# Issuing the first up product of the next MLP group ahead of the last down product of a group

## The chip, the cores and the metric

One NeuronCore of a Trainium2 chip runs the whole program. The metric is the device time of one execution in microseconds, as the median of several runs; smaller is better. PE is the matmul engine, DVE the vector engine, ACT the scalar engine, POOL the general one, SP the engine that issues most transfers.

## The reference

Attention with a window and a few global keys makes x of 1536 tokens by 512. A dense MLP follows, then a layer of eight experts with one expert per token:

```python
x = attention(q, k, v)                       # 1536 x 512
h = x @ w_in                                 # 1536 x 2048
g = np.maximum(h, 0.0) + alpha * np.minimum(h, 0.0)
x2 = g @ w_out                               # 1536 x 512
logits = x2 @ w_gate + modality_bias[modality_id]
e_idx = np.argmax(logits, axis=1)
out[mask] = gate_w[mask, None] * (np.maximum(x2[mask] @ w1[e], 0.0) @ w2[e])
```

## The kernel before

The kernel is written by hand engine by engine; each engine's program is a list in the order of the code, and semaphores tie them. There is no scheduler: where a line stands is where its instructions stand in the engine's queue. The change is in PE's program for the MLP.

The MLP takes the 1536 tokens in four groups of 384 (GT = 3 tiles of 128 tokens, NG = 4). The hidden width of 2048 is cut into FC = 16 blocks of 128. For block j of group g:

- `up(g, j, ...)` makes the up product: for each of four chunks of the input width, `thrice` issues three matmuls of 384 columns (lines 1242 to 1244: high part by high part, high by low, low by high, which together give the precision of float32). That is 12 matmuls, into `banks[j % 2]`. It first waits on `hT_ready` for the block that had that bank before (line 1250).
- DVE's `hidden` (lines 863 to 868) reads the bank, applies the activation (865, 866) and splits the result in a high and a low part, `h_h` and `h_l` (867, 868), in one of two buffers; the last step signals `hT_ready`. It waits on `h_ready` (the up product is done) and on `hT_used` (the down product that used the buffer is done).
- `down(j)` waits on `hT_ready` (line 1287), and adds the block's share to three accumulators of 128 tokens by 512, `wide[0]` (two) and `wide[1]` (one): 9 matmuls of 512 columns. The last signals `hT_used`.

`nxt(j)` is the up product of the same group. Inside a group the order on PE is up(j+1), down(j); before the change a group other than the first opens with up(0), up(1), down(0), and every group ends with up(15), down(14), down(15). Between some of the down products of a group stand short pieces of work for the group before: transposes of its rows (`turn_row`), its `logits`, and `count_experts`.

After a group's last down product ACT copies the accumulators to `x2row` (lines 564 and 565, the second for the third accumulator) and signals `x2_copied` with each copy; SP then stores the rows. PE waits on `x2_copied` (line 1301) ahead of down(0) of the next group, since that overwrites the accumulators.

Group 0 is written out, groups 1 and 2 are two turns of a loop over a register g (`pe.Fori(1, NG - 1)`, line 1362 is its branch), and group 3 is written out again. In the loop, addresses into `x_hl` and the values waited for depend on g, and PE's sequencer computes them; they are listed as ISA or REGISTER_ALU in the order of instructions and as FUSED_REGOPS or ALU_OP of PEldq in the trace.

```python
nxt = lambda j: up(g, j, order0[j] if first else j, banks[j % 2], first)
if not first:
    nxt(0)
for j in range(FC):
    if j + 1 < FC and not (first and j < 2 * AHEAD - 1):
        nxt(j + 1)
    if j == 0:
        pe.wait_ge(x2_copied, 2 * g + 2)
    down(j)
```

Of the kernel before, what the change touches and what calls it, by code (L numbers as in the profile page):

```python
# [21 lines left out]
def bass_attention_moe_kernel(nc: bass.Bass, q, k, v, n_global, n_local, w_in, w_out, alpha,  # L22
# [9 lines left out]
    FC = F1 // P  # L32
# [26 lines left out]
    with ExitStack() as ctx:  # L59
# [6 lines left out]
        banks = [ctx.enter_context(nc.psum_tensor(f"bank{i}", [P, 512], F32)) for i in range(2)]  # L66
# [264 lines left out]
        def mlp_w(j, m):  # L331

            return wts[:, j, m]
# [9 lines left out]
        def low_part(i):  # L343

            return (ahead_low, i + 1) if i < PIECES else (w_low, i - PIECES + 1)
# [881 lines left out]
        def _(pe):  # L1227
            def turn(dst, srcs, signal):
                for i, src in enumerate(srcs):
                    last = pe.transpose(dst[:, i * P:(i + 1) * P], src, ident[:])  # L1230
                last.then_inc(signal, 1)
# [8 lines left out]
            def thrice(acc, lhs, rhs, start, stop):  # L1240

                pe.matmul(acc, lhs[0], rhs[0], start=start, stop=False)  # L1242
                pe.matmul(acc, lhs[0], rhs[1], start=False, stop=False)  # L1243
                return pe.matmul(acc, lhs[1], rhs[0], start=False, stop=stop)  # L1244

            def up(g, j, w, acc, first=False, cs=range(DC)):
                if 0 in cs:
                    if first:
                        pe.wait_ge(*low_part(2 * j))
                    pe.wait_ge(hT_ready, g * FC + j + 1)  # L1250
                for c in cs:
                    last = thrice(acc[:, 0:GW], [mlp_w(w, m)[:, c * P:(c + 1) * P] for m in (0, 1)],
                                  [x_hl[:, bass.ds(g // GPB * 2 * DC + m * DC + c, 1), bass.ds(g % GPB * GW, GW)
                                        ].squeeze(1) for m in range(2)], c == 0, c == DC - 1)
                if DC - 1 in cs:
                    last.then_inc(h_ready, 1)
# [24 lines left out]
            def after_attention(windowed_path):  # L1281

                def group(g, first=False, last=False):
                    def down(j):
                        if first:
                            pe.wait_ge(*low_part(2 * j + 1))
                        pe.wait_ge(hT_ready, g * FC + j + 3)
                        for a in range(GT):
                            acc = wide[0][:, a * 512:(a + 1) * 512] if a < 2 else wide[1][:, 0:512]
                            last = thrice(acc, [h[:, j % 2, a * P:(a + 1) * P] for h in (h_h, h_l)],  # L1290
                                          [mlp_w(order0[j] if first else j, m) for m in (2, 3)], j == 0, j == FC - 1)
                        last.then_inc(hT_used, 1)

                    nxt = lambda j: up(g, j, order0[j] if first else j, banks[j % 2], first)
                    if not first:
                        nxt(0)
                    for j in range(FC):
                        if j + 1 < FC and not (first and j < 2 * AHEAD - 1):
                            nxt(j + 1)
                        if j == 0:  # L1300
                            pe.wait_ge(x2_copied, 2 * g + 2)
                        down(j)
                        if first and j < AHEAD:

                            if windowed_path:
                                pe.wait_ge(att_done, BLOCKS * NP + 1 + j)
                            nxt(AHEAD + j)
                        if last:
                            if j < GT:
                                turn_row(g - 1, j)  # L1310
                            if 1 <= j <= GT:
                                logits(g - 1, j - 1)
                            if j == 5:
                                count_experts(g - 1)
                            if j == 11:
                                early_table()
                            if j == 13:
                                pe.wait_ge(x_gathered, 16)
                                turn(wide[2], [xg0[:, c * P:(c + 1) * P] for c in range(DC)], xg_turned)
                        elif not first:  # L1320
                            if j in (0, 1, 3):
                                turn_row(g - 1, (0, 1, 3).index(j))
                            if j in (2, 4, 6):
                                logits(g - 1, (2, 4, 6).index(j))
                            if j == 10:
                                count_experts(g - 1)

                def turn_row(g, a):

                    if isinstance(g, int) and g == NG - 1 and a == 1:  # L1330
                        pe.wait_ge(x2_middle, 1)
                    else:
                        pe.wait_ge(x2_copied, 2 * g + (3 if a < 2 else 4))
                    turn(wide[2][:, a % 2 * 512:a % 2 * 512 + 512], [x2row[:, a, c * P:(c + 1) * P] for c in range(DC)],
                         x2_turned)

                def logits(g, a, last_group=False):
                    pe.wait_ge(x2T_ready, g * GT + a + 1)
                    for c in range(DC):
                        last = pe.matmul(wide[1][:, 512 + a * E:512 + (a + 1) * E], x2T_last[:, a, c * P:(c + 1) * P] if last_group else x2T[:, c], wg_sb[:, c],  # L1340
                                         start=c == 0, stop=c == DC - 1)
                    last.then_inc(logits_ready, 1)

                def count_experts(g):

                    pe.wait_ge(hot_ready, g + 1)
                    hots = eh[:, bass.ds(g * GT, GT)].rearrange("p a e -> p (a e)")
                    for m, w in enumerate((tri_r, ones_r)):
                        last = pe.matmul(wide[1][:, 512 + (m + 1) * GT * E:512 + (m + 2) * GT * E], w[:], hots,
                                         start=True, stop=True)  # L1350
                    last.then_inc(ranks_ready, 1)

                def early_table():

                    pe.wait_ge(lo_ready, 1)
                    pe.wait_ge(early_made, 1)
                    for i in range(NT - GT):
                        last = pe.matmul(wide[1][:, 592:594], lo_hot[:, i], early_val[:, i], start=i == 0, stop=i == NT - GT - 1)
                    last.then_inc(early_ready, 1)

                group(0, first=True)
                with pe.Fori(1, NG - 1) as g:
                    group(g)
                group(NG - 1, last=True)
                def keep_warm(n):
                    for _ in range(n):
# [72 lines left out]
                for i in range(NT):  # L1439
                    last = pe.matmul(wide[1][:, 512:512 + 2 * NW], lo_hot[:, i], hi_val[:, i].rearrange("p m s -> p (m s)"),  # L1440
                                     start=i == 0, stop=i == NT - 1)
                last.then_inc(slots_ready, 1)
                pe.wait_ge(hi_ready, 2)
                for i in range(NT):
                    last = pe.matmul(banks[0][:, 0:NW], lo_hot[:, i].bitcast(F32), hi_gate[:, i],
                                     start=i == 0, stop=i == NT - 1)
# [88 lines left out]
            with pe.Else():  # L1535
                turn_rest()
                with pe.Fori(0, B * HP) as n:
# [5 lines left out]
                    for s in range(2 * QT):  # L1543
# [9 lines left out]
                        for u in range(QT):  # L1553
                            last = pe.matmul(banks[0][:, 0:DH], pT[:, u], vraw[:, u, i], start=u == 0, stop=u == QT - 1)
# [30 lines left out]
```

## Time and profile before

| | us |
|---|---|
| runs of the kernel before | 595.3, 595.3, 596.23 |
| median | 595.3 |
| the profiled execution's own time | 594.69 |
| its span in the profile | 592.8 |
| PE busy in the span | 580.2 |
| DVE busy in the span | 330.7 |

The span is measured inside the program, from its first to its last instruction; the profiled execution's own time holds 1.89 us more, which lie around it. A row of the timeline gives the start of an instruction and its duration in microseconds. Matmuls are pipelined: each lasts longer than the distance to the start of the next, so the pace of PE is read from start to start, and the span of its idle time in brackets is counted from the modelled end of the one before. PEld is the load of weights for the matmul that follows, PEldq the sequencer's own operations on PE. In the MLP the profiled execution has group 0 until about 168 us, the loop's two turns until about 240 and 312, and the last group until 386; the routing and the experts follow.

### The profile page before, as it was taken

What the parts mean: (1) busy time and instruction counts of PE and PEld (TensorE: products, weight loads), DVE (VectorE), ACT (ScalarE), POOL (GpSimd) and SP (SyncE); (2) the same over time, 40 slices, a digit from 0 to 9 for tenths busy, and PEclk for the clock granted to TensorE, in tenths of its full rate; (3) what the DMA queues carried; (4) which work ended last, traced back from release to release, by engine and by line L of the source; (5) the groups of instructions that cost most, each with busy time, mean ns of one, the idle gap of its engine ahead of it and who ended that gap; (6) DMA issues with size and microseconds to landing.
All of it is one profiled execution on the core that took longest, in us unless ns stands there. A gap on an engine that the chain in (4) does not pass through costs nothing.

```text
span 592.8 us, 10688 instructions
## 1 busy us (share of the span) xinstructions
PE 580.2 (98%) x3319; PEld 488.6 (82%) x3320; DVE 330.7 (56%) x846; ACT 187.0 (32%) x435; POOL 120.8 (20%) x187
## 2 busy tenths in 40 slices
PE   8999999999999999999999999999999999999995
PEld 4777777898989998899988999888778788877874
DVE  5877888787544465444554567684222279721211
ACT  4888887442010000100001005031221377521121
POOL 4444544996000000000000000001111112211110
PEclk9999999999999999999999999998999999999999
DMA  7976642562010000100001008015511169211110
GB/s 151 196 152 101 148 124 59 158 183 86 1 54 1 0 2 0 53 0 0 0 0 54 1 2 283 18 54 178 195 53 35 35 189 357 95 53 36 35 53 16
DMA packets 74544, 47.63 MB, mean 80 GB/s; under 512 B 52751, under 2 KB 60943, under 8 KB 74512
## 3 DMA queue, kind: packets, MB, share of 16 engines
q1 hardware_dynamic: 70288, 39.50, 23.8%
q0 software_dynamic: 2480, 7.34, 3.7%
q10 hardware_dynamic: 1744, 0.39, 0.3%
q8 instruction: 16, 0.26, 0.2%
q14 instruction: 16, 0.13, 0.1%
HBM read 40.93 MB, written 7.08 MB: 81 GB/s over the span
## 4 chain that ended last, share of the span: by engine, by line
PE 93%; DVE 4%; issue 2%; ACT 1%; DVEq 0%
PE wide L1242 13%; PE bank L1242 12%; PE wide L1244 12%; PE wide L1243 12%; PE bank L1244 11%; PE bank L1243 11%; PE wide L1230 9%; PE wide L1467 4%; PE bank L1492 4%; PE wide L1340 2%; PE wide L1237 1%; PE bank L1480 1%; DVE h_act L865 1%; DVE h_l L868 1%; DVE h_act L866 1%
## 5 line engine op out<-in xcount | busy, mean ns | idle before, releaser
L865 DVE TENSOR_SCALAR h_act<-bank,alpha_sb 128x384 f32<-128x384 f32 x62 | 38.3, 618 | 108.3 <-PE bank L1244 108.3
L1242 PE MATMUL bank<-x_hl,wts 128*128 (+1 forms) x248 | 85.3, 344 | 0.0
L1244 PE MATMUL bank<-x_hl,wts 128*128 (+1 forms) x248 | 83.5, 337 | 0.0
L1243 PE MATMUL bank<-x_hl,wts 128*128 (+1 forms) x248 | 83.3, 336 | 0.0
L1242 PE MATMUL wide<-wts,h_h 128*128 128x512 f32 x192 | 75.7, 394 | 2.3 <-DVE h_l L868 2.3
L1244 PE MATMUL wide<-wts,h_l 128*128 128x512 f32 x192 | 75.8, 395 | 0.0
L1243 PE MATMUL wide<-wts,h_h 128*128 128x512 f32 x192 | 75.7, 394 | 0.0
L1124 DVE TENSOR_TENSOR hg_l<-wide,hg_h 128x256 fp32r<-128x256 f32 (+1 forms) x45 | 21.7, 510 | 60.1 <-ACT hg_h L605 59.7
L1242 PE MATMUL wide<-wts,hg_h 128*128 (+1 forms) x120 | 51.8, 431 | 0.2 <-issue 0.2
L1242 PE MATMUL bank<-wts,xg_h 128*128 (+1 forms) x120 | 49.6, 414 | 0.3 <-DVE xg_l L1117 0.3
L1242 PEld LDWEIGHTS bank<-x_hl,wts 128*128 128x128 f32 x248 | 46.7, 188 | 1.7
L1243 PEld LDWEIGHTS bank<-x_hl,wts 128*128 128x128 f32 x248 | 46.6, 188 | 1.6
L1244 PE MATMUL wide<-wts,hg_l 128*128 (+1 forms) x120 | 47.6, 396 | 0.0
L756 POOL DMA_INDIRECT xg<-x_scratch,source x1 | 1.2, 1217 | 226.8 <-DVE source L1021 226.8
L1243 PE MATMUL wide<-wts,hg_h 128*128 (+1 forms) x120 | 47.3, 394 | 0.0
L1244 PE MATMUL bank<-wts,xg_l 128*128 (+1 forms) x120 | 47.1, 393 | 0.0
L1243 PE MATMUL bank<-wts,xg_h 128*128 (+1 forms) x120 | 46.9, 391 | 0.0
L1244 PEld LDWEIGHTS bank<-x_hl,wts 128*128 128x128 f32 x248 | 46.5, 188 | 0.0
L517 ACT ACTIVATE p_sc<-t_sc,neg_m 128x256 f32<-128x256 f32 x96 | 46.3, 488 | 0.0
L1242 PEld LDWEIGHTS wide<-wts,h_h 128*128 128x128 f32 x192 | 36.0, 188 | 11.4 <-DVE h_l L868 3.0
L868 DVE TENSOR_TENSOR h_l<-h_act,h_h 128x384 fp32r<-128x384 f32 x64 | 43.5, 680 | 2.2
L601 ACT ACTIVATE hrow<-bank 128x512 f32<-128x512 f32 x30 | 17.9, 598 | 82.9 <-PE bank L1244 82.1
(211 smaller groups left out, 1027.6 us busy)
## 6 DMA issues: line engine op xcount, KB each, us to landing
stage<-in_moe_w SPq DMA_DIRECT2D x32, 512.0 KB, 6.5
ring<-in_moe_w_in SPq DMA_DIRECT2D x16, 256.0 KB, 2.9
ring<-in_moe_w_out SPq DMA_DIRECT2D x16, 256.0 KB, 2.8
v_raw<-in_v SPq DMA_DIRECT2D x16, 192.0 KB, 2.8
x_scratch<-x2row SPq DMA_DIRECT2D x4, 768.0 KB, 4.0
k_raw<-in_k SPq DMA_DIRECT2D x14, 192.0 KB, 3.4
q_raw<-in_q SPq DMA_DIRECT2D x14, 192.0 KB, 3.8
v_win<-in_v SPq DMA_DIRECT2D x16, 96.0 KB, 2.6
```

Source lines behind the costliest of these rows:

```text
L517: act.activation(p_sc[:, bp, i, a, 0:w], t_sc[:, bp, i, a, 0:w], ACT.Exp, bias=neg_m[:, bp, 2 * i + a:2 * i + a + 1], scale=-1.0, accum_ou ...
L601: act.activation(hrow[:, u * 512:(u + 1) * 512], banks[u][:], ACT.Relu).then_inc(hrow_ready, 1)
L865: link(ts(h, acc, 0.0, alpha_sb[:, j:j + 1], ALU.min, ALU.mult))
L868: tt(h_l, h, h_h.bitcast(F32), ALU.subtract).then_inc(hT_ready, 1)
L1124: tt(part(hg_l), wide[0][:, c0 * P:c1 * P], part(hg_h).bitcast(F32), ALU.subtract).then_inc(hg_low, 1)
L1230: last = pe.transpose(dst[:, i * P:(i + 1) * P], src, ident[:])
L1242: pe.matmul(acc, lhs[0], rhs[0], start=start, stop=False)
L1243: pe.matmul(acc, lhs[0], rhs[1], start=False, stop=False)
L1244: return pe.matmul(acc, lhs[1], rhs[0], start=False, stop=stop)
L1340: last = pe.matmul(wide[1][:, 512 + a * E:512 + (a + 1) * E], x2T_last[:, a, c * P:(c + 1) * P] if last_group else x2T[:, c], wg_sb[:, c], ...
L1467: last_ = pe.matmul(SB[:, i, a], q_T[half, par, t * P:(t + 1) * P], keys, start=True, stop=True)
L1492: last_ = pe.matmul(OB[bp][i * DH:i * DH + DH, t % 2 * P:t % 2 * P + P], vals, p_T[:, bp, i, a * WIN + c * P:a * WIN + c * P + P], start=c ...
```

## The change

The up product of block 0 of the next group is issued ahead of the last down product of a group, and no longer at the head of its own group. It holds for groups 0, 1 and 2; the last group has no next one. All else of PE's program, and the programs of the other engines, are unchanged.

```diff
--- before.py
+++ after.py
@@ -1292,11 +1292,11 @@
                         last.then_inc(hT_used, 1)
 
                     nxt = lambda j: up(g, j, order0[j] if first else j, banks[j % 2], first)
-                    if not first:
-                        nxt(0)
                     for j in range(FC):
                         if j + 1 < FC and not (first and j < 2 * AHEAD - 1):
                             nxt(j + 1)
+                        if j == FC - 1 and not last:
+                            up(g + 1, 0, 0, banks[0])
                         if j == 0:
                             pe.wait_ge(x2_copied, 2 * g + 2)
                         down(j)
```

PE at the end of group 0, before: down(14) ends, down(15) follows, then the jump into the loop and the first up product of group 1 (`wide0` and `wide1` are the accumulators, `bank0` and `bank1` the banks of the up products).

```order
L1244 MATMUL wide1<-wts,h_l 128x512
L1242 MATMUL wide0<-wts,h_h 128x512 [waits hT_ready,w_low]
...
L1244 MATMUL wide1<-wts,h_l 128x512
L1362 UNCONDITIONAL_BRANCH
L1362 ISA
L1242 ISA [waits hT_ready]
L1242 ISA
L1242 MATMUL bank0<-x_hl,wts 128x384
```

PE at the same place, now:

```order
L1244 MATMUL wide1<-wts,h_l 128x512
L1242 MATMUL bank0<-x_hl,wts 128x384 [waits hT_ready]
...
L1244 MATMUL bank0<-x_hl,wts 128x384
L1242 MATMUL wide0<-wts,h_h 128x512 [waits hT_ready,w_low]
...
L1244 MATMUL wide1<-wts,h_l 128x512
L1362 UNCONDITIONAL_BRANCH
L1362 ISA
L1242 ISA [waits hT_ready]
L1242 ISA
L1242 MATMUL bank1<-x_hl,wts 128x384
```

The twelve matmuls into bank 0 stand between the two down products, and the loop begins with bank 1, that is with up(1).

PE at the end of a turn of the loop, before:

```order
L1244 MATMUL wide1<-wts,h_l 128x512
L1287 REGISTER_ALU
L1242 MATMUL wide0<-wts,h_h 128x512 [waits hT_ready]
...
L1244 MATMUL wide1<-wts,h_l 128x512
L1362 REGISTER_ALU
L1362 COMPARE_AND_BRANCH
```

PE at the same place, now:

```order
L1244 MATMUL wide1<-wts,h_l 128x512
L1250 ISA
L1242 ISA [waits hT_ready]
L1242 MATMUL bank0<-x_hl,wts 128x384
L1243 ISA
L1243 MATMUL bank0<-x_hl,wts 128x384
L1244 MATMUL bank0<-x_hl,wts 128x384
...
L1287 REGISTER_ALU
L1242 MATMUL wide0<-wts,h_h 128x512 [waits hT_ready]
```

The moved product brings its own operations on registers: one for the wait and two for each of its four chunks. Those at the head of the loop stay, since up(1) is now the first to use its addresses.

## Rows read from the trace of the kernel before

**Rows 1.** The page, part 1: busy time of each engine, share of the span, instructions.
```profile
PE 580.2 (98%) x3319; PEld 488.6 (82%) x3320; DVE 330.7 (56%) x846; ACT 187.0 (32%) x435; POOL 120.8 (20%) x187
```

**Rows 2.** Waits of PE, whole span: us in total, times, longest us.
```profile
PE wide L1242 <- DVE h_l L868: 2.3, 8, 0.7
```

**Rows 3.** Windows: window, its length, busy us of each engine, PE's granted clock, DMA.
```profile
166.00:238.00 72.00, 71.59 (x375) 64.55 (x374) 35.98 (x80) 3.48 (x6) 0.00 (x0) 1.00 0.03 12
...
385.00:592.00 207.00, 201.11 (x980) 161.57 (x978) 86.64 (x155) 68.37 (x105) 33.44 (x44) 0.99 0.29 99
```

**Rows 4.** Timeline, end of group 0: start us, us, engine, line, operation, [idle before].
```profile
160.89 0.56 DVE L868 TENSOR_TENSOR h_l<-h_act,h_h 128x384 fp32r<-128x384 f32 x1
...
163.18 0.39 PE L1242 MATMUL wide<-wts,h_h 128*128 128x512 f32 x1
...
163.38 0.62 DVE L865 TENSOR_SCALAR h_act<-bank,alpha_sb 128x384 f32<-128x384 f32 x1 [1.93 <-PE bank L1244]
...
165.02 0.56 DVE L868 TENSOR_TENSOR h_l<-h_act,h_h 128x384 fp32r<-128x384 f32 x1
165.03 0.40 PE L1244 MATMUL wide<-wts,h_l 128*128 128x512 f32 x1
...
165.73 0.47 PE L1242 MATMUL wide<-wts,h_h 128*128 128x512 f32 x1 [0.30 <-DVE h_l L868]
...
166.03 0.39 PE L1243 MATMUL wide<-wts,h_h 128*128 128x512 f32 x1
```

**Rows 5.** Timeline, start of group 1: up(1) ends, down(0) begins.
```profile
170.15 0.62 DVE L865 TENSOR_SCALAR h_act<-bank,alpha_sb 128x384 f32<-128x384 f32 x1 [4.56 <-PE bank L1244]
...
171.79 0.56 DVE L868 TENSOR_TENSOR h_l<-h_act,h_h 128x384 fp32r<-128x384 f32 x1
...
171.86 0.34 PE L1244 MATMUL bank<-x_hl,wts 128*128 x1
...
172.40 0.50 PE L1242 MATMUL wide<-wts,h_h 128*128 128x512 f32 x1 [0.21 <-DVE h_l L868]
...
172.74 0.39 PE L1243 MATMUL wide<-wts,h_h 128*128 128x512 f32 x1
```

**Rows 6.** Timeline, PE alone, at the two other group ends.
```profile
237.80 0.51 PE L1242 MATMUL wide<-wts,h_h 128*128 128x512 f32 x1 [0.21 <-DVE h_l L868]
...
244.53 0.50 PE L1242 MATMUL wide<-wts,h_h 128*128 128x512 f32 x1 [0.21 <-DVE h_l L868]
...
309.91 0.50 PE L1242 MATMUL wide<-wts,h_h 128*128 128x512 f32 x1 [0.20 <-DVE h_l L868]
...
316.74 0.47 PE L1242 MATMUL wide<-wts,h_h 128*128 128x512 f32 x1 [0.30 <-DVE h_l L868]
```

**Rows 7.** Timeline, ACT's copies of the accumulators and PE beside them, two group ends.
```profile
167.62 0.39 PE L1244 MATMUL wide<-wts,h_l 128*128 128x512 f32 x1
...
167.84 0.33 PE L1242 MATMUL bank<-x_hl,wts 128*128 x1
...
168.04 1.02 ACT L564 COPY x2row<-wide 128x1024 f32<-128x1024 f32 x1 [27.17 <-PE wide L1244]
...
168.95 0.59 ACT L565 COPY x2row<-wide 128x512 f32<-128x512 f32 x1
...
169.78 0.19 PEld L1242 LDWEIGHTS bank<-x_hl,wts 128*128 128x128 f32 x1
...
241.15 0.59 ACT L565 COPY x2row<-wide 128x512 f32<-128x512 f32 x1
...
241.91 0.19 PEld L1242 LDWEIGHTS bank<-x_hl,wts 128*128 128x128 f32 x1
```

**Rows 8.** Sequencer operations of three lines: count, duration ns min/median/max, first and last start.
```profile
L1242 PEldq FUSED_REGOPS  x5: 55/120/187, 166.0 to 167.4; - x5
...
L1287 PEldq ALU_OP  x1: 32/32/32, 169.6 to 169.6; - x1
...
L1362 PEldq COMPARE_BRANCH  x1: 226/226/226, 237.9 to 237.9; - x1
```

## The prediction

> **What bounds the kernel now.** I read the page first: PE is busy for 580.2 us of a span of 592.8 [rows 1], so nothing but work taken off PE, or idle time of PE closed, can move the end much. Then the waits of PE alone: in the MLP the only work that PE waits for is DVE's last step of the split of h, line 868, eight times and 2.3 us in all, the longest 0.7 [rows 2]. The windows show that PE's granted clock is 1.00 in the MLP's second group [rows 3]. Then the timeline around the end of a group, where the eight waits are to be found.
>
> Inside a group the order is up(j+1), down(j). DVE turns the up product j into h while PE does down(j-1) and up(j+1). h(14), the one that down(14) needs, is ready at 160.89 + 0.56 = 161.45, and down(14) starts at 163.18 without a gap: 1.7 us of slack [rows 4]. At a group's end the order loses one of its two covers, twice. For down(15) there is only down(14): nine matmuls, the first at 163.18 and the last at 165.03, eight steps of 0.231 us, so the next would start at 165.26; DVE begins h(15) at 163.38 and ends at 165.58; PE starts at 165.73 [rows 4]. In the next group the order is up(0), up(1), down(0), and h(0) is covered by up(1) alone: DVE runs from 170.15 to 172.35, the last matmul of up(1) starts at 171.86 and down(0) at 172.40 [rows 5]. The chain of DVE is 2.20 us long both times, each cover about 2.1, and the handoffs come on top.
>
> **What an idle moment costs.** The waits view counts idle time only from the modelled end of a matmul, and leaves out the slow restart. I price them from start to start. First place: from 165.03 to 166.03 are 1.00 us for two steps that take 0.23 each elsewhere, so 0.54 lost [rows 4]. Second place: from 171.86 to 172.74 are 0.88 for a step of 0.17 and one of 0.23, so 0.48 lost [rows 5]. The other two group ends show the same pair, with idle times of 0.21, 0.21, 0.20 and 0.30 beside 0.30 and 0.21 at the first [rows 4 to 6], so the same price. Three group ends by 1.02 are 3.06 us. The remaining two of the eight waits lie in group 0 and at the end of the last group, and the change touches neither.
>
> **The change part by part.**
>
> *up(g+1, 0) goes between down(14) and down(15).* Its twelve matmuls are moved, none is added. h(15) now has down(14) and the up product as cover, 9 x 0.231 + 12 x 0.176 = 4.2 us (an up step is 0.176: eleven of them lie between 167.84 and 169.78, where the weights for the next product are loaded beside the twelfth matmul [rows 7]) against 2.2 and a handoff of 0.15, as everywhere inside a group; the first loss goes. h(0) of the next group has down(15) and up(1), 4.2 us too; the second goes. h(1) keeps what it had, down(0) and up(2). DVE takes the h in the same order; it is idle for 4.56 us before the row at 170.15 [rows 5], so it can take h(0) 2 us earlier. Bank 0 is free, since h(14) has been made at 161.45 [rows 4]. **-3.06 us.**
>
> *down(0) now comes one up product nearer to the end of the old group.* It may overwrite the accumulators only when ACT has copied them to x2row. The copies start when down(15) is done and lie today beside up(0) and up(1); afterwards only beside up(1). The last down matmul starts at 167.62, the copies end at 168.95 + 0.59 = 169.54, and PE's sequencer passes the wait at 169.6 [rows 7, 8]. With one up product, 167.84 and twelve matmuls on, the weight load of down(0) would fall where that of up(1) falls today, at 169.78 [rows 7]: 0.24 us after the copies, and 0.17 at the second group end (241.74 and 241.91). The handoff from DVE at the first idle moment took 165.58 to 165.73, so 0.15 to the matmul. So this just fits, and is what is late next. From below: 0. From above: if the wait shows, PE pays a gap and a restart, priced like today's at about 0.5, thus 1.5 us over three. I take 0.1 in all, being nearer to the row that fits, and keep both ends. **+0.1 us.** Behind this wait on PE stand down(0), the transposes of the old rows and up(2), and behind them DVE; ACT and SP, which stores x2row, wait for nothing of it.
>
> *Address arithmetic.* In the loop over g the moved product is addressed by g + 1, so PE's sequencer computes eight addresses and a wait value once more, in each of two turns. Such an operation takes 0.055 to 0.187 us [rows 8]. Those of up(0) today run from 166.0 to 167.4, for matmuls that start from 167.84 on: the sequencer is ahead by well over a microsecond, and the new ones come behind a long unbroken stretch of matmuls, where it is at least as far ahead. Cover: down(14) in PE's queue. From below 0; from above, with the cover gone, 8 x 0.187 = 1.5 us a turn. I take 0, by the rows at 166.0.
>
> *The loop's branch* takes 0.226 us [rows 8] and stays behind down(15), as now; the queue holds down(15) then as now. 0.
>
> *Other queues.* No DMA, and nothing of DVE, ACT, POOL or SP is moved; what they do for later stages is released by PE's progress, so it comes 3 us earlier with it.
>
> Sum: -3.06 + 0.1 = -2.96. The profiled execution took 594.69 us, which gives 591.7; it lies 0.6 under the median of 595.3, and from the median the forecast is **592.3 us**.
>
> **A rule against the count.** The granted clock stands at 1.00 in the second group, with both kinds of idle moment in it [rows 3]; so full speed, 2.4 GHz, is already there, and the idle moments cost their length and no more. The Trainium skill, TensorE: Matmul & The Clock Gate, section "A second HAM failure mode: psum-queue depth-cycling", says that short idle moments between groups of matmuls that cycle through PSUM banks can make the clock fall and rise again, which would make the change worth more than its idle time. The trace disagrees with that here.
>
> **The rivals.**
>
> 1. *The wait for the copies takes the place.* ACT's copies, or the signal, come 0.2 us later than the trace has them, relative to down(15). Against it: 0.24 and 0.17 us of room. For it: at the second group end the room is hardly above the 0.15 of a handoff. With 0.5 lost at each of three group ends the gain is 1.5: 593.8 us. Chance 0.10.
>
> 2. *The gain isn't passed on.* The MLP ends 3 us earlier and the routing or the first expert tile waits for something that isn't tied to PE. For it: DMA's share behind 385 is 0.29 against 0.03 in the second group [rows 3]. Against it: PE is busy for 201.11 of the 207.00 us behind 385 [rows 3], and the loads there are released by steps that move with PE. 595.3 us. Chance 0.05.
>
> 3. *Slower: the sequencer falls behind.* The doubled address arithmetic of the loop isn't covered. The place is up(g+1, 0) and up(1) in the loop's two turns, at 1.5 us for each, four times: 6.0 - 3.06 = +2.9, 598.2 us. It decides from the point where the sequencer's lead is under one operation of 0.187 us at each matmul; above half of that price the change loses. Against it: its lead of more than a microsecond in [rows 8], right behind a place where it had been held. Chance 0.03.
>
> 4. *The clock gains too.* Each idle moment would hold the clock back for a while. The windows show a clock under 1 behind 385 (0.99 over 207.00 us, about 2 us of loss, [rows 3]) and 1.00 in the second group, so 2 us is the most that could come back, if the change reached that stage: 590.3. Chance 0.02.
>
> **How the numbers follow.** My forecast has 0.80, its own range 591.5 to 593.3: from no wait at all to a partly visible one, and the 0.6 between the runs of before on either side. A measurement of this kernel can tell 0.2%, 1.2 us, from no change, so faster means under 594.1. To it belong my case (0.80), the clock's (0.02) and half of the first rival: 0.87. Within 0.2%: the rest of the first rival and the second, 0.09. Slower: 0.04, the third and what I haven't thought of. The range that holds 8 in 10 reaches to the first rival: 591.3 to 594.0.
>
> **What would show it.** In the profile after: the waits of PE on line 868 fall from eight to two; around each group end down(15) starts one step, 0.17 us, behind the last matmul of up(0), with 0.23 from its first start to its second; DVE's line 865 for h(0) starts before down(15) does; the weight load of down(0) starts no later than 0.2 us behind that of up(1)'s last matmul. A gap ahead of down(0) that ends with line 565 of ACT shows the first rival; a gap inside up(g+1, 0) the third. MLP shorter by 3 us but span unchanged shows the second. The prediction is wrong if the end of the MLP moves by less than 2 us.

## The result, and the profile after

Twelve runs of each kernel, in turn on one chip: the changed kernel has a median of 594.54 us (593.39 to 595.89), the kernel before 595.4 (594.63 to 596.95). The ratio is 0.9975, with a 95% interval of 0.9964 to 0.9986: faster by 1.5 us, give or take 0.7, where 3.0 were forecast, and the median lies above the forecast range (594.54 against its upper end of 594.0). The two medians themselves differ by 0.9 us, which is inside the interval. The profiled execution took 593.39 us, its span 591.5.

The page of the changed kernel, busy times (beside [rows 1]):

```profile
span 591.5 us, 10704 instructions
...
PE 579.2 (98%) x3319; PEld 488.5 (83%) x3320; DVE 330.6 (56%) x846; ACT 187.6 (32%) x435; POOL 120.9 (20%) x187
```

The waits of PE, whole span (beside [rows 2]): us in total, times, longest.

```profile
PE wide L1242 <- DVE h_l L868: 0.9, 2, 0.7
```

Six of the eight waits are gone, as the prediction said, and the two that stay are those in group 0 and at the end of the last group. The timeline around the end of group 0 (beside [rows 4, 5, 7]; start us, us, engine, line, operation) shows how:

```profile
164.66 0.56 DVE L868 TENSOR_TENSOR h_l<-h_act,h_h 128x384 fp32r<-128x384 f32 x1
164.67 0.39 PE L1244 MATMUL wide<-wts,h_l 128*128 128x512 f32 x1
...
164.91 0.33 PE L1242 MATMUL bank<-x_hl,wts 128*128 128x384 f32 x1
...
166.84 0.33 PE L1244 MATMUL bank<-x_hl,wts 128*128 128x384 f32 x1
167.01 0.39 PE L1242 MATMUL wide<-wts,h_h 128*128 128x512 f32 x1
...
167.21 0.62 DVE L865 TENSOR_SCALAR h_act<-bank,alpha_sb 128x384 f32<-128x384 f32 x1 [1.98 <-PE bank L1244]
...
167.24 0.40 PE L1243 MATMUL wide<-wts,h_h 128*128 128x512 f32 x1
...
168.84 0.56 DVE L868 TENSOR_TENSOR h_l<-h_act,h_h 128x384 fp32r<-128x384 f32 x1
168.86 0.39 PE L1244 MATMUL wide<-wts,h_l 128*128 128x512 f32 x1
...
169.09 0.33 PE L1242 MATMUL bank<-x_hl,wts 128*128 x1
...
170.20 0.59 ACT L565 COPY x2row<-wide 128x512 f32<-128x512 f32 x1
...
171.02 0.33 PE L1244 MATMUL bank<-x_hl,wts 128*128 x1
...
171.20 0.39 PE L1242 MATMUL wide<-wts,h_h 128*128 128x512 f32 x1
...
171.43 0.40 PE L1243 MATMUL wide<-wts,h_h 128*128 128x512 f32 x1
```

DVE ends h(15) at 165.22, while PE is in the moved up product (164.91 to 167.01); down(15) follows at 167.01 without a gap, and its second matmul 0.23 later. DVE makes h(0) of the next group from 167.21 to 169.40, under down(15) and up(1). ACT's copies end at 170.79, and down(0) starts at 171.20, 0.18 behind the last matmul of up(1): the wait that was thought to be late next isn't seen. The weight load of down(0) starts at 171.03, 0.24 behind the copies; at the other two group ends it is 0.16 behind them.

So the MLP gained what was counted. Its length can be read from the first down product to the first product of the experts, line 1242 into a bank from xg_h:

```profile
103.50 0.39 PE L1242 MATMUL wide<-wts,h_h 128*128 128x512 f32 x1
...
385.67 0.39 PE L1242 MATMUL bank<-wts,xg_h 128*128 128x512 f32 x1
```

in the kernel before, and in the changed one

```profile
103.29 0.39 PE L1242 MATMUL wide<-wts,h_h 128*128 128x512 f32 x1
...
382.41 0.39 PE L1242 MATMUL bank<-wts,xg_h 128*128 128x512 f32 x1
```

Between the two rows are 282.17 us before and 279.12 after. That is 3.05 us less, where the sum had 2.96. But the span is only 1.3 us shorter. The experts lost the rest: in each of their tiles PE transposes the next tile's tokens once (line 1230 from xg). The rows of this at the start and at the end of thirteen tiles, before and then after:

```profile
415.56 0.60 PE L1230 MATMUL wide<-ident,xg 128*128 128x128 f32 x4
...
579.79 0.60 PE L1230 MATMUL wide<-ident,xg 128*128 128x128 f32 x4
```

```profile
412.32 0.60 PE L1230 MATMUL wide<-ident,xg 128*128 128x128 f32 x4
...
578.54 0.60 PE L1230 MATMUL wide<-ident,xg 128*128 128x128 f32 x4
```

Between them are 164.23 us before and 166.22 after, or **12.63 and 12.79 us a tile**. No line of code in the tiles was changed, and 1.99 us were lost there. Read one tile matmul by matmul, the two traces run in step but for one place, the turn of the loop, where the last down product of a tile is followed by the first up product of the next. Before:

```profile
434.67 0.39 PE L1244 MATMUL wide<-wts,hg_l 128*128 x1
434.83 0.19 PEld L1242 LDWEIGHTS bank<-wts,xg_h 128*128 128x128 f32 x1 [0.19 <-issue]
434.90 0.43 PE L1242 MATMUL bank<-wts,xg_h 128*128 x1
...
435.17 0.39 PE L1243 MATMUL bank<-wts,xg_h 128*128 x1
```

After:

```profile
431.49 0.39 PE L1244 MATMUL wide<-wts,hg_l 128*128 x1
431.85 0.19 PEld L1242 LDWEIGHTS bank<-wts,xg_h 128*128 128x128 f32 x1 [0.40 <-issue]
431.86 0.49 PE L1242 MATMUL bank<-wts,xg_h 128*128 x1
...
432.19 0.40 PE L1243 MATMUL bank<-wts,xg_h 128*128 x1
```

The step over the loop's turn is 0.23 us before, the usual one, and 0.37 after, and the next step is 0.33 in place of 0.27. As a mean over the thirteen turns the two steps together take 0.55 us before and 0.70 after, and all the rest of a tile takes 12.08 us in both. So the whole loss lies in these two steps. The weight load has waited for "issue", that is for nothing that a semaphore shows; I read it as coming late from PE's sequencer. What the sequencer does there, line 1458 (the load of the expert's number of this tile, with a register operation ahead of it and one behind), before and after:

```profile
L1458 PEldq FUSED_REGOPS  x2: 42/96/151, 433.7 to 434.2; - x2
L1458 PEldq TENSOR_LOAD <-te_i x1: 302/302/302, 433.8 to 433.8; - x1
L1458 PEldq SEQ_ASSERT  x1: 18/18/18, 434.4 to 434.4; - x1
```

```profile
L1458 PEldq FUSED_REGOPS  x2: 42/96/151, 430.6 to 431.2; - x2
L1458 PEldq TENSOR_LOAD <-te_i x1: 299/299/299, 430.7 to 430.7; - x1
L1458 PEldq SEQ_ASSERT  x1: 18/18/18, 431.4 to 431.4; - x1
```

From the load to the assertion behind it are 0.6 us before and 0.7 after (starts are given to a tenth), in the same instructions. The sequencer had hardly a lead left here before the change either: the row at 434.83 shows 0.19 us without a weight load, and two ordinary steps take 0.46 us where the turn took 0.50, and 0.55 in the mean. So a pause of the sequencer at this place can reach PE almost whole.

### The profile page after: what moved, and what is told of

It reads as the page before. It is cut to its first block, busy times and chain, and to the rows that moved or that the text cites. A ratio compares the mean times of both kernels' runs of the same rounds, so it can differ in the third digit from the quotient of the medians.

```text
span 591.5 us, 10704 instructions
## 1 busy us (share of the span) xinstructions
PE 579.2 (98%) x3319; PEld 488.5 (83%) x3320; DVE 330.6 (56%) x846; ACT 187.6 (32%) x435; POOL 120.9 (20%) x187
## 4 chain that ended last, share of the span: by engine, by line
PE 95%; DVE 2%; issue 2%; ACT 1%; DVEq 0%
PE wide L1242 13%; PE bank L1242 13%; PE wide L1244 12%; PE wide L1243 12%; PE bank L1244 12%; PE bank L1243 12%; PE wide L1230 9%; PE wide L1467 4%; PE bank L1492 4%; PE wide L1340 2%; PE bank L1480 1%; PE wide L1237 1%; PE bank L1445 0%; DVE t_sc L920 0%; DVE h_l L868 0%
## 5 line engine op out<-in xcount | busy, mean ns | idle before, releaser
L1244 PEld LDWEIGHTS wide<-wts,h_l 128*128 128x128 f32 x192 | 36.0, 188 | 7.8
```

## The experiments

**Theory A: the place of the code.** Counted in the built program, the change makes the code of PE ahead of the loop over tiles 8 instructions longer (24 more in group 0, 8 more in the loop's body, 24 fewer in the last group; in the body nine register operations come with the moved product, and one at the loop's head goes). So the tile loop lies 8 instructions further on, and somewhere in its head, I supposed, the sequencer waits for the fetch of code. **Theory B: the order of the MLP** puts the engines in other phases in the experts, and the loop's turn is late for that reason.

All kernels of this group differ from the kernel before (b_) or the changed one (a_) in one directive, which pads PE's code so that what follows it starts at slot k of a block of 256 instructions, and jumps over the padding:

```diff
-                n_tiles = pe.value_load(totals_i[0:1, 0:1], min_val=1, max_val=NS)
+                n_tiles = pe.value_load(totals_i[0:1, 0:1], min_val=1, max_val=NS); pe.addr_align(256, k, max_nops=0)
                 with pe.Fori(1, NS) as t:
```

Two instructions follow it ahead of the loop; the body has 176. First round, k = 128, 0 and 8 in the kernel before, 0 in the changed one:

> The kernel before, with one directive ahead of the loop over expert tiles on PE that pads its code so that the loop begins at slot 128 of a block of 256 instructions; its body of some 175 instructions then runs over a block's end. Nothing else differs. Theory A (where the loop's code lies sets what its head costs each turn): the distance between two tiles, 12.62 us in the kernel before and 12.78 in the changed one, goes to 12.78 or above, and the run is 2 us or more slower than before. Theory B (the order of work in the MLP sets it, through the phases of the engines): the distance stays at 12.62 and the time within 0.3 us of before.

> The kernel before with the loop over expert tiles placed at slot 0 of a block, so that its whole body lies in one. Theory A: distance of tiles at most 12.62 us. Theory B: 12.62 us too. With the run at slot 8 it tells whether a place finer than the block matters.

> The same at slot 8: the change had moved the loop by 8 instructions. If what matters is whether the body runs over a block's end, 12.62 us as at slot 0. If a shift by 8 within a block matters (a finer line), 12.62 at one of the two and 12.78 at the other. Theory B: 12.62 at both.

> The changed kernel with the loop over expert tiles at slot 0 of a block. Theory A: distance of tiles back to 12.62 us or less, so the 3.05 us of the MLP stay to the end: 592.3 us, 3 under before. Theory B: 12.78 us as in the changed kernel, and 1 to 1.3 us under before.

Measured, as the mean of the same thirteen tiles, with the step over the loop's turn in a typical tile:

| kernel | slot | us a tile | step | MLP, us | time |
|---|---|---|---|---|---|
| before | as built | 12.63 | 0.23 | 282.17 | 595.4 |
| changed | as built | 12.79 | 0.37 | 279.12 | 0.9975 of before |
| b_al128 | 128 | 12.67 | 0.23 | 282.48 | 1.0004 [0.9989, 1.0018] |
| b_al0 | 0 | 12.68 | 0.24 | 282.07 | one run |
| b_al8 | 8 | 12.65 | 0.24 | 282.05 | one run |
| a_al0 | 0 | 12.65 | 0.23 | 279.57 | 0.9951 [0.9932, 0.9969] |

The changed kernel at slot 0 has the order of the changed MLP and the short distance of tiles: theory B falls. Its gain in the MLP stays to the end. Over all fourteen profiles but that of a_copy2 below, the MLP takes 282.05 to 282.48 us in the five of the kernel before and 279.12 to 279.57 in the eight of the changed one. But theory A in the form in which I had put it fails too: at 128 a block's end lies in the middle of the loop's body, and no cost of it can be told. (b_al0 has one tile of 13.17 us; without it its mean is 12.64.) What is left is a costly place that is narrow. Second round, in the changed kernel: a block's end behind, well behind, and in front:

> The changed kernel with its loop over expert tiles placed so that the code ahead of it begins at slot 84 of a block of 256: the loop's body of 176 instructions then ends some 6 instructions behind the block's end. The run at 128 showed that an end of a block in the middle of the body costs little. Theory A1 (the costly place is a block's end in the last instructions ahead of the jump back): distance of tiles 12.78 us as in the changed kernel, and 2 us slower than the changed kernel at slot 0. Theory A2 (the costly place is a block's end in the head, right behind the jump's target): 12.65 us here, and the cost at slot 252. Theory A3 (neither: a finer line than the block): any of the two.

> The changed kernel with the loop's head across a block's end (slot 252). A1: 12.65 us between tiles. A2: 12.78 us or more.

> The changed kernel at slot 96: the body ends some 18 instructions behind a block's end. A1 in a narrow form (only the last few instructions matter): 12.65 us. A1 in a wide form (the fetch of the next block begins when it is crossed and isn't done at the jump): 12.78 us here as well, and falling towards 12.65 at 128.

| kernel | slot | block's end lies in | us a tile | step | time |
|---|---|---|---|---|---|
| a_al84 | 84 | the last 6 instructions of the body | 12.66 | 0.23 | 0.9917 [0.9894, 0.9939] |
| a_al96 | 96 | 18 ahead of the body's end | 12.67 | 0.25 | one run |
| a_al252 | 252 | the loop's head | **12.79** | 0.38 | one run |

A2 holds: of these three only the block's end in the head, right behind the target of the jump, brings the changed kernel's distance back. (The ratio of a_al84 stands on four runs on another chip, at a mean clock of 0.995 against 0.992 of the kernel before beside it. That alone is about 1.8 us, so its 0.9917 isn't the loop's doing.) The loss without any of the change, and how narrow the place is:

> The kernel before, with nothing of the change, and its loop over expert tiles placed at slot 252, so that the loop's head runs across a block's end. If the place alone makes the loss: 12.79 us between tiles, against 12.63 in the kernel before, and the run about 2 us slower than before (ratio 1.003 to 1.004). If the place costs only together with the change in the MLP: 12.63 to 12.67 us and the time of before.

> The changed kernel placed 8 slots ahead of 252, the distance by which the change had moved the loop. If the costly place is that of the head's first dozen instructions, the head is now inside a block and the block's end comes only in the first matmuls of the tile: 12.65 us. If it is any place near a block's end: 12.79 us.

| kernel | slot | us a tile | step | time |
|---|---|---|---|---|
| b_al252 | 252 | **12.79** | 0.37 | 1.0034 [1.002, 1.0047] |
| a_al244 | 244 | 12.65 | 0.23 | one run |

The kernel before, with nothing of the MLP touched, gets 2.0 us slower (0.0034 x 596.09) when its tile loop is put at 252, and its steps over the turn go from 0.23 to 0.37. Eight slots ahead of that the changed kernel is free of it: the head's first dozen instructions are then inside one block. Eight instructions are just what the change had shifted the loop by.

**Where the sequencer pauses.** The traces of these runs show the pause itself. A turn in the changed kernel at slot 252:

```profile
L1458 PEldq FUSED_REGOPS  x2: 42/96/151, 434.0 to 434.6; - x2
L1458 PEldq TENSOR_LOAD <-te_i x1: 297/297/297, 434.3 to 434.3; - x1
```

From the register operation to the load are 0.3 us here and 0.1 in both kernels as built. Read to the nanosecond in the packed traces, as medians of thirteen turns:

| profiles | first register operation to the load, us | load to the next register operation, us |
|---|---|---|
| kernel before as built, and slots 0, 8, 84, 96, 128, 244 (ten) | 0.10 | 0.36 to 0.41 |
| changed kernel as built (two) | 0.10 | 0.54, 0.55 |
| slot 252, either kernel (two) | 0.30 | 0.37 |

So there is one pause of 0.14 to 0.2 us in each turn of the four slow profiles. At slot 252 it lies ahead of the load, and in the changed kernel as built behind it, one instruction later. From that I estimate that this kernel's loop lies one slot ahead of 252, at 251, and that of the kernel before eight slots further ahead, at 243.

The pause isn't a transfer of code from memory. The page of the changed kernel lists two queues that carry instructions, and of these a single packet moves between 432 and 585 us, while the loop turns eleven times:

```profile
q8 instruction: 16, 0.26, 0.2%
q14 instruction: 16, 0.13, 0.1%
```

(packets, MB, share of 16 engines), and between 432 and 585 us alone:

```profile
q14 instruction: 1, 0.01, 0.0%
```

The same stretch of a_al252 and b_al252 has one packet too. What the sequencer does in the pause stays open; that its place follows the place of the code is shown.

**The wait for the copies.** The prediction took 0.1 us for it and feared 1.5. The kernel makes one more copy on ACT, whose result nobody reads, ahead of the one that releases down(0). It starts from the changed kernel at slot 0:

```diff
-                act.copy(x2row[:, 2], wide[1][:, 0:D]).then_inc(x2_copied, 1)
+                act.copy(ring[:, 0], wide[1][:, 0:D]); act.copy(x2row[:, 2], wide[1][:, 0:D]).then_inc(x2_copied, 1)
```

> The changed kernel at slot 0, with ACT making one more copy of the third accumulator to a buffer that isn't read, ahead of the one that releases down(0): the release comes about 0.5 us later at each group end. If the cover of the copies is what the trace shows (0.24 us of room at the first end), down(0) starts 0.3 to 0.4 us late at three group ends and the MLP is 0.9 to 1.3 us longer than in the changed kernel (279.1 us between the first down product and the first expert product). If there were more room than that, nothing is seen; if today's cover were already used up, 1.5 us.

One run of it was made. The end of group 0 in its trace:

```profile
170.87 0.61 ACT L565 COPY x2row<-wide 128x512 f32<-128x512 f32 x1
...
171.22 0.34 PE L1244 MATMUL bank<-x_hl,wts 128*128 x1
171.61 0.19 PEld L1242 LDWEIGHTS wide<-wts,h_h 128*128 128x128 f32 x1 [0.37 <-issue]
171.62 0.50 PE L1242 MATMUL wide<-wts,h_h 128*128 128x512 f32 x1
...
171.95 0.39 PE L1243 MATMUL wide<-wts,h_h 128*128 128x512 f32 x1
```

The MLP took 280.27 us, 1.15 more than the changed kernel's 279.12, inside what was expected. The steps into down(0) at the three ends are 0.40, 0.47 and 0.39, and the ones behind them 0.33, 0.33 and 0.34, against 0.40 for two steps where nothing waits: 0.33, 0.40 and 0.33 lost, 1.06 in all. So the release had little room: half a microsecond more on ACT takes a third of the gain back.

**The version that beats both**, beside the changed kernel on one chip:

> The changed kernel as it is, on the same chip as the next one: 1 to 1.5 us under before, 12.79 us between tiles.

> The changed kernel at slot 0 once more, the version that should beat both: 3 us under before (ratio 0.995) and about 2 us under the changed kernel, 12.65 us between tiles. If the earlier gain was the chip's scatter, it lies within 0.5 us of the changed kernel.

| kernel | median, us | ratio | us a tile |
|---|---|---|---|
| before | 596.09 | 1 | |
| a_again, as built | 594.75 | 0.9976 [0.9963, 0.9990] | 12.78 |
| a_al0_again, slot 0 | 593.22 | 0.9955 [0.9935, 0.9974] | 12.65 |

The turn of the tile loop in the kernel at slot 0 (timeline of PE):

```profile
432.80 0.39 PE L1244 MATMUL wide<-wts,hg_l 128*128 x1
433.02 0.50 PE L1242 MATMUL bank<-wts,xg_h 128*128 x1
433.36 0.40 PE L1243 MATMUL bank<-wts,xg_h 128*128 x1
```

The step over the turn is 0.22. The changed kernel as built comes out at 0.9976 where it was 0.9975, and with one directive it gains 2.7 us over before by the ratio, 1.5 over itself as built, where 3 and about 2 were expected. The intervals of the two overlap a little; that the two differ rests on the distance of tiles, which is 12.78 to 12.79 in the four slow profiles (changed kernel as built twice, a_al252, b_al252) and 12.63 to 12.68 in the ten others. Two steps at the turn take 0.70 to 0.72 us in the four and 0.54 to 0.58 in the ten, and the rest of a tile 12.08 to 12.11 in all fourteen.

## Why the prediction was wrong

- **The two idle moments at each group end, -3.06 us: right**, in place, cause and size. Priced one by one from start to start, the six cost 3.0 us before (0.47 to 0.54 each), and none of them is left; the MLP as a whole is 3.05 us shorter. Pricing them from start to start was needed: the waits view fell by 1.4 us only (2.3 to 0.9).
- **The copies, +0.1: right, at the lower end.** No gap is seen; the room of 0.24, 0.16 and 0.16 us is what [rows 7] had, 0.24 and 0.17, and the run with one more copy uses it up.
- **The address arithmetic, 0: right.** The group end inside the loop gained like the others.
- **The loop's branch in the MLP, 0: right.** No step is longer at the turn of the MLP's loop.
- **"What they do for later stages ... comes 3 us earlier with it": the step that failed.** I had followed which engine releases what, and nothing is released late. What I left out is that a change to PE's program also moves the code behind it. It moved the tile loop by eight instructions, and with the loop there PE's sequencer pauses in its head, where it has no lead to spare. The sum had no term for it. It measured 0.15 us in each of thirteen tiles, 2.0 us. The same cost appears in the kernel before when its loop alone is put at slot 252, and goes from the changed kernel when its loop is put at slot 0. The third rival named the right part of PE, the sequencer, but looked for it in the MLP, where the lead is more than a microsecond; the second rival had the right stage, a shorter MLP whose gain isn't all passed on, and gave it 0.05, but for transfers that PE would wait for. The step of [rows 8] that I read in the MLP should have been read in every loop of PE.
- **The clock, rival 4: no.** The MLP's window is at 1.00 as before, and the idle moments gave back their own length.
- The prediction's own sign of being wrong, an MLP shorter by less than 2 us, did not come: the count of the MLP held, and the forecast of the end did not.
- The balance: 0.21 us gained ahead of the first down product, where nothing was changed, + 3.05 - 1.99 = 1.27; the spans differ by 1.3.

Open is where exactly the loops lie in the two kernels as built. The slots given above for them, 251 and 243, are estimates from the place of the pause and the shift by eight; no run was placed there. Open too is how long the block is. The directive counts slots in blocks of 256, and of the slots tried only 252 lies just ahead of a multiple of 256; but 256 is a multiple of 32, 64 and 128 too, and a block of one of these lengths would give the same table. A slot such as 124 or 60 would tell them apart and wasn't tried.

## What to carry to other kernels

When instructions are added to or taken from an engine's program, read the loops that come behind them, not only those that were changed: compare the distance of turns in both traces, and where it moved in code that didn't, look at the step over the loop's turn and for "issue" ahead of it. This loop's head, with a load of a register and two branches, had no slack to lose. Put such a loop at a fixed place (here slot 0), so that the next edit doesn't move it. And price a short wait by the distance of the starts around it, not by the idle time in the waits view: 0.54 us against 0.30 here.

## What the hardware showed that I had not expected

A jump back to a loop's head that lies at slot 252 of a block of 256 instructions made the first matmul of the turn 0.14 us later than one at slot 0, 8 or 128 (kernel before) or 0, 84, 96 or 244 (changed kernel). The sequencer's own operations are as long as before (0.302 and 0.299 us for the load); the time lies between them, as one pause at the instruction that the table above gives, and with no transfer of code beside it. The Trainium skill, Advanced Engine Details and Errata, section "ISA Cache", gives cache lines of 16 KB, 256 instructions. The traces agree with the 16 KB as far as queue q8 goes, whose 16 packets carry 0.26 MB; that a line's end is what makes the pause is not shown, since no run tells 256 from a shorter length. A multiple of 256 in the middle or in the last instructions of the body of 176 cost nothing that could be told (12.66 and 12.67 us a tile).

Around the end of the MLP every profile has a stretch at a lower clock, between 388 and 410 us: in the changed kernel

```profile
400.00:405.00 5.00, 5.00 (x22) 4.17 (x22) 2.52 (x13) 0.33 (x1) 0.09 (x1) 0.66 0.39 77
```

(window, its length, busy us of the engines, granted clock 0.66, DMA). Of the two levels, 2.4 and 1.2 GHz, the lower held for part of that window: 0.34 x 5 = 1.7 us lost; the kernel before has 0.85 and 0.81 in the two windows from 400 to 410, which is 1.7 too, and a_al0 has 0.91 over 380 to 400 besides. Five profiles lost 1.7 us there, eight lost twice and one (a_al252) three times that; the stretch from the first product of the experts to the first of the thirteen tiles took 29.9 to 30.1, 31.3 to 32.5 and 33.2 us in them. In the thirteen tiles behind it the granted clock is 1.00 in all fourteen profiles. The mean clock of the changed kernel's twelve runs is 0.991 to 0.995; the seven at 0.991 or 0.992 took 595.1 us on average, the five at 0.994 or 0.995 took 593.9. That is the scatter in which a gain of 3 us had to be seen, and why the distance of tiles, which lies behind it, was the better gauge.
